# Two heads' softmax sums in one tile, and output tiles transposed on VectorE

### Which function is being tuned?

```python
scores = cap * tanh((q @ k.T) / sqrt(64) / cap)
attn = exp(scores - max) / (sum(exp(scores - max)) + 1e-09)
x = (attn @ v)                      # heads laid side by side: (4*448, 768)
h = x @ w_in                        # (1792, 2048)
g = where(h > 0, h, exp(min(h, 0)) - 1)
out = g @ w_out                     # (1792, 768)
```

### Which lines change?

The sums of two heads go into one tile of 128 partitions: a head's 112 rows are folded to 64 (ScalarE moves one half across partitions, VectorE adds it), the first head of the pair on partitions 0 to 63 and the second on 64 to 127. One pair of matmuls with a block matrix of ones then gives the denominators, one gap later in the order. An output tile is transposed by one VectorE instruction in blocks of 32 x 32, straight from PSUM to `y_rows`; so that its rows come out in order, the loads of q take row c*112+p instead of p*4+c. The output leaves in runs of 32 columns (128 bytes): SyncE's queue stores a batch in four transfers during the stage after the next one begins, and the last batch tile by tile, two of its last tile's four transfers from ScalarE's queue.

```diff
-    q_t = q.rearrange("b h (p c) d -> b h p c d", c=NT)
+    q_t = q.rearrange("b h (c p) d -> b h p c d", c=NT)
-    out_t = out.rearrange("(b p c) m -> b p c m", b=B, c=NT)
+    out_t = out.rearrange("(b i t) (c r j) -> b r i t c j", b=B, t=BLOCKS, r=QUADS, j=BLK)
...
-        y_rows = sb("y_rows", [T, NT, DM])
+        y_rows = sb("y_rows", [P, BLOCKS, CO, BLK])
...
+        def store_batch(eng, m, r):
+            return eng.dma_start(out_t[m, r].rearrange("i t c j -> i (t c) j"),
+                                 y_rows[r * BLK:(r + 1) * BLK, :, :, :].rearrange("i t c j -> i (t c) j"))
+        def store_tile(eng, m, c, r):
+            return eng.dma_start(out_t[m, r, :, :, c], y_rows[r * BLK:(r + 1) * BLK, :, c, :])
...
+                    if b > 1 and 1 <= s <= QUADS:
+                        sp.wait_ge(y_rows_ready, (b - 1) * CO)
+                        store_batch(sp, b - 2, s - 1).then_inc(out_stored, 16)
...
-                for i in range(2):
-                    nc.tensor.matmul(den_ps[:, 0:S], ones_half[i][:, :], sum_hi[i][:, :], start=i == 0, stop=False)
-                    last = nc.tensor.matmul(den_ps[:, 0:S], ones_half[i][:, :], sum_lo[i][:, :],
-                                            start=False, stop=i == 1)
+                nc.tensor.matmul(den_ps[:, 0:S], ones_block[:, :], sum_hi[:, :], start=True, stop=False)
+                last = nc.tensor.matmul(den_ps[:, 0:S], ones_block[:, :], sum_lo[:, :], start=False, stop=True)
...
-            def turn(m, c):
-                for t in range(NT):
-                    last = nc.tensor.transpose(acc_ps[c % 2][0:T, t * P:(t + 1) * P],
-                                               y_cols[c % 2][:, t * T:(t + 1) * T], ident[:, :])
...
+                    gap(b, plan[s][2])
                     if s and s % 2 == 0:
                         denominators(n // 2 - 1)
-                    gap(b, plan[s][2])
...
+            def move_half(n):                                   # ScalarE, every head
+                nc.scalar.copy(fold[mine, :], sums[other, :]).then_inc(half_moved, 1)
-                nc.scalar.copy(sum_hi[n % 2][:, :], sums[:, :]).then_inc(sum_hi_ready, 1)
+                nc.scalar.copy(sum_hi[:, :], fold[:, :]).then_inc(sum_hi_ready, 1)
-                nc.scalar.copy(y_cols[c % 2][:, :], acc_ps[c % 2][:, 0:S]).then_inc(y_copied, 1)
...
+            def add_half(n):                                    # VectorE, every head
+                nc.vector.tensor_add(fold[mine, :], sums[mine, :], fold[mine, :]).then_inc(fold_ready, 1)
-                nc.vector.tensor_sub(sum_lo[n % 2][:, :], sums[:, :],
-                                     sum_hi[n % 2][:, :].bitcast(F32)).then_inc(sum_lo_ready, 1)
+                nc.vector.tensor_sub(sum_lo[:, :], fold[:, :], sum_hi[:, :].bitcast(F32)).then_inc(sum_lo_ready, 1)
...
-                nc.vector.tensor_copy(y_rows[:, :, c * P:(c + 1) * P],
-                                      acc_ps[c % 2][0:T, :].rearrange("p (t c) -> p t c", t=NT)).then_inc(y_rows_ready, 1)
+                nc.vector.transpose(y_rows[:, :, c, :],
+                                    acc_ps[c % 2][:, 0:S].rearrange("p (i t) -> p t i", t=BLOCKS)).then_inc(y_rows_ready, 1)
...
                     if j >= COMPACT and s % 2 == 1:
+                        invert(b, j, 0)
                         invert(b, j, 1)
...
-                    if j >= COMPACT and s % 2 == 0:
-                        invert(b, j, 0)
```

More of the change, by code:

```diff
@@ L46 @@
 GAPS = (
-    [[[("yt", -1), ("h", 0)], [("h", 1)], [("h", 2)]]]
+    [[[("h", 0)], [("h", 1)], [("h", 2)]]]
     + [[[("h", t)], [("h", t + 1)], [("h", t + 2)]] for t in (3, 6, 9, 12)]
@@ L57 @@
 LAST_GAPS = GAPS[:-1] + [[quarters(18, 1), quarters(19, 1), quarters(20, 4) + [("yt", CO - 1)]]]
+BLK = 32
+BLOCKS = S // BLK
+QUADS = P // BLK
 COMPACT = 4
@@ L118, in attention_feed_forward @@
         v_pair = [sb(f"v_pair{i}", [T, NT, 2, D], F32R) for i in range(2)]
-        ones_half = [sb(f"ones_half{i}", [T, P], F32R) for i in range(2)]
+        ones_block = sb("ones_block", [P, P], F32R)
         prob = [sb(f"prob{u}", [T, 2, S]) for u in range(2)]
@@ L123, in attention_feed_forward @@
         prob_lo = [sb(f"prob_lo{u}", [T, 2, S], F32R) for u in range(2)]
-        sums = sb("sums", [T, S])
-        sum_hi = [sb(f"sum_hi{i}", [T, S], F32R) for i in range(2)]
-        sum_lo = [sb(f"sum_lo{i}", [T, S], F32R) for i in range(2)]
+        sums = sb("sums", [P, S])
+        fold = sb("fold", [P, S])
+        sum_hi = sb("sum_hi", [P, S], F32R)
+        sum_lo = sb("sum_lo", [P, S], F32R)
         o_lo = sb("o_lo", [P, S])
@@ L141, in attention_feed_forward @@
         g_lo = sb("g_lo", [P, KF, S], F32R)
-        y_cols = [sb(f"y_cols{i}", [P, S]) for i in range(2)]
-        y_rows = sb("y_rows", [T, NT, DM])
+        y_rows = sb("y_rows", [P, BLOCKS, CO, BLK])
         t_ps = pb("t_ps", [P, 512])
@@ L155, in attention_feed_forward @@
         ones_ready = sem("ones_ready")
-        ones_half_ready = sem("ones_half_ready")
+        ones_block_ready = sem("ones_block_ready")
+        sums_cleared = sem("sums_cleared")
         ident_zero = sem("ident_zero")
@@ L177, in attention_feed_forward @@
         sums_ready = sem("sums_ready")
+        half_moved = sem("half_moved")
+        fold_ready = sem("fold_ready")
         sum_hi_ready = sem("sum_hi_ready")
@@ L203, in attention_feed_forward @@
         g_hi_ready = sem("g_hi_ready")
-        y_copied = sem("y_copied")
-        y_turned = sem("y_turned")
         y_rows_ready = sem("y_rows_ready")
@@ L217, in prob_of @@
         def prob_of(s, u, feed):
-            return prob[u] if feed or s % 2 == 0 else y_rows[:, 2 * u:2 * u + 2, 0:S]
+            if feed or s % 2 == 0:
+                return prob[u]
+            flat = y_rows[:, :, :, :].rearrange("p t c j -> p (t c j)")
+            return flat[0:T, 2 * u * S:2 * (u + 1) * S].rearrange("p (j s) -> p j s", j=2)
         def scores_of(m):
@@ L346, in _ @@
                             weights(b - 1, item)
[L348 to L352, removed]
+            for c in range(CO):
+                sp.wait_ge(y_rows_ready, (B - 1) * CO + c + 1)
+                for r in range(QUADS if c < CO - 1 else QUADS // 2):
+                    store_tile(sp, B - 1, c, r).then_inc(last_stored, 16)
+            sp.wait_ge(last_stored, 16 * QUADS * CO)
+            sp.wait_ge(out_stored, 16 * QUADS * (B - 1))
         @block.tensor
@@ L435, in denominators @@
                     pe.wait_ge(recip_ready, recips_before(p))
-                for i in range(2):
-                    pe.wait_ge(sum_hi_ready, 2 * (p - PAIRS) + i + 1)
-                    nc.tensor.matmul(den_ps[:, 0:S], ones_half[i][:, :], sum_hi[i][:, :], start=i == 0, stop=False)
-                    pe.wait_ge(sum_lo_ready, 2 * (p - PAIRS) + i + 1)
-                    last = nc.tensor.matmul(den_ps[:, 0:S], ones_half[i][:, :], sum_lo[i][:, :],
-                                            start=False, stop=i == 1)
+                pe.wait_ge(sum_hi_ready, p - PAIRS + 1)
+                nc.tensor.matmul(den_ps[:, 0:S], ones_block[:, :], sum_hi[:, :], start=True, stop=False)
+                pe.wait_ge(sum_lo_ready, p - PAIRS + 1)
+                last = nc.tensor.matmul(den_ps[:, 0:S], ones_block[:, :], sum_lo[:, :], start=False, stop=True)
                 last.then_inc(den_done, 1)
@@ L527, in output @@
                     last.then_inc(chunk_done, 1)
-            def turn(m, c):
-                pe.wait_ge(y_copied, m * CO + c + 1)
-                for t in range(NT):
-                    last = nc.tensor.transpose(acc_ps[c % 2][0:T, t * P:(t + 1) * P],
-                                               y_cols[c % 2][:, t * T:(t + 1) * T], ident[:, :])
-                last.then_inc(y_turned, 1)
             def gap(b, items):
@@ L546, in gap @@
                         output(b - 1, item[1], item[2])
[L547 to L551, removed]
                     elif item[0] == "flush":
@@ L571, in _ @@
             pe.wait_ge(ones_ready, 2)
-            pe.wait_ge(ones_half_ready, 2)
+            pe.wait_ge(ones_block_ready, 2)
             transpose_qk(2)
@@ L636, in round_prob, with round_sum @@
                 nc.scalar.copy(prob_hi[u][:, :, :], prob[u][:, :, :]).then_inc(prob_hi_ready, 1)
-            def round_sum(n):
+            def move_half(n):
+                mine, other = (slice(0, D), slice(D, P)) if n % 2 == 0 else (slice(D, P), slice(0, D))
                 act.wait_ge(sums_ready, 3 * (n - H + 1))
-                wait(act, den_done, (n - H) // 2)
-                nc.scalar.copy(sum_hi[n % 2][:, :], sums[:, :]).then_inc(sum_hi_ready, 1)
+                wait(act, sum_lo_ready, (n - H) // 2)
+                nc.scalar.copy(fold[mine, :], sums[other, :]).then_inc(half_moved, 1)
+            def round_sum(p):
+                act.wait_ge(fold_ready, 2 * (p - PAIRS + 1))
+                wait(act, den_done, p - PAIRS)
```

(69 more changed lines are left out.)

### What did one profiled run look like?

How to read it: one execution, slowest core, us unless ns; L and a number is a source line. 1 busy time by engine, 2 the same in 40 slices (tenths; PEclk the granted TensorE clock), 3 DMA queues, 4 the chain that set the end, 5 groups by cost and what they waited for, 6 DMA issues and landing times.

```text
span 709.1 us, 9708 instructions
## 1 busy us (share of the span) xinstructions
PE 695.4 (98%) x3451; PEld 613.9 (87%) x3451; DVE 521.7 (74%) x833; ACT 475.2 (67%) x659; POOL 69.7 (10%) x105
## 2 busy tenths in 40 slices
PE   7999999999999999999999999999999999999997
PEld 5665799888899999999999999999999989999996
DVE  4898999998998888789775978788877774442000
ACT  6999699899877487888877548888876632331000
POOL 4432100001110000001010000001101000000000
PEclk9999999999999999999999999999999999999999
DMA  6356377898688675566566375558574446566542
GB/s 145 78 149 163 125 239 261 258 293 270 214 248 256 212 226 194 172 224 191 179 170 209 112 231 198 159 165 263 166 217 136 170 154 221 211 233 251 209 177 79
DMA packets 120543, 138.79 MB, mean 196 GB/s; under 512 B 70840, under 2 KB 96272, under 8 KB 114352
## 3 DMA queue, kind: packets, MB, share of 16 engines
q1 hardware_dynamic: 116304, 130.93, 57.4%
q0 software_dynamic: 3264, 7.02, 3.4%
q10 hardware_dynamic: 928, 0.23, 0.1%
HBM read 107.39 MB, written 30.76 MB: 195 GB/s over the span
## 4 chain that ended last, share of the span: by engine, by line
PE 84%; DVE 11%; issue 2%; ACT 2%; DMA 1%; SPq 0%; POOL 0%; DVEq 0%; POOLq 0%; ACTq 0%
PE acc_ps L450 19%; PE acc_ps L449 19%; PE acc_ps L451 19%; PE o_ps L401 4%; PE s_ps L380 4%; PE s_ps L386 4%; PE o_ps L422 3%; PE o_ps L426 3%; DVE w_pair L884 2%; PE t_ps L364 2%; DVE prob_lo L765 2%; PE acc_ps L533 2%; DVE e_sb L865 1%; DVE q_los L746 1%; PE den_ps L440 1%
## 5 line engine op out<-in xcount | busy, mean ns | idle before, releaser
L449 PE MATMUL acc_ps<-g_hi,w_pair 128*128 128x448 f32 x384 | 141.0, 367 | 0.0
L450 PE MATMUL acc_ps<-g_lo,w_pair 128*128 128x448 f32 x384 | 140.8, 367 | 0.0
L451 PE MATMUL acc_ps<-g_hi,w_pair 128*128 128x448 f32 x384 | 140.7, 366 | 0.0
L449 PE MATMUL acc_ps<-x_hi,w_pair 128*128 128x448 f32 x379 | 139.7, 369 | 1.0 <-DVE e_sb L865 1.0
L451 PE MATMUL acc_ps<-x_hi,w_pair 128*128 128x448 f32 x379 | 138.8, 366 | 0.0
L450 PE MATMUL acc_ps<-x_lo,w_pair 128*128 128x448 f32 x379 | 138.8, 366 | 0.0
L625 ACT ACTIVATE prob<-s_ps,tanh_scale 112x896 f32<-112x896 f32 x78 | 78.2, 1002 | 20.4 <-PE s_ps L386 20.3
L628 ACT ACTIVATE prob<-prob,cap_sb 112x896 f32<-112x896 f32 x84 | 87.8, 1046 | 2.7
L674 ACT ACTIVATE e_sb<-acc_ps 128x448 f32<-128x448 f32 x64 | 34.6, 541 | 78.9 <-PE acc_ps L451 66.1
L765 DVE TENSOR_TENSOR prob_lo<-prob,prob_hi 112x896 fp32r<-112x896 f32 x72 | 78.1, 1084 | 1.9 <-ACT prob_hi L636 1.6
L449 PEld LDWEIGHTS acc_ps<-x_hi,w_pair 128*128 128x128 f32 x379 | 71.2, 188 | 8.6 <-DVE w_pair L884 1.3
(11 more groups left out here) (90 smaller groups left out, 1088.0 us busy)
## 6 DMA issues: line engine op xcount, KB each, us to landing
w_pair<-w_split SPq DMA_DIRECT2D x48, 768.0 KB, 4.9
w_pair<-w_split SPq DMA_DIRECT2D x36, 1024.0 KB, 5.0
w_split<-w_pair SPq DMA_DIRECT2D x16, 768.0 KB, 5.2
w_split<-w_pair SPq DMA_DIRECT2D x12, 1024.0 KB, 7.8
w_raw<-in_moe_w_in SPq DMA_DIRECT2D x16, 384.0 KB, 3.9
w_raw<-in_moe_w_out SPq DMA_DIRECT2D x12, 512.0 KB, 5.8
qk_nat<-in_q SPq DMA_DIRECT2D x48, 112.0 KB, 3.1
v_nat<-in_v SPq DMA_DIRECT2D x48, 112.0 KB, 3.1
```

Source lines behind the costliest of these rows:

```text
L449: nc.tensor.matmul(acc[:, 0:S], wh, rows_hi(a), start=first and a == 0, stop=False)
L450: nc.tensor.matmul(acc[:, 0:S], wh, rows_lo(a), start=False, stop=False)
L451: last = nc.tensor.matmul(acc[:, 0:S], wl, rows_hi(a), start=False, stop=final and a == blocks[-1])
```

### How fast was the old version?

| | |
|---|---|
| median of 3 runs | 711.68 us (710.56 to 713.41) |
| profiled execution, its time and its span | 710.93 us, 709.1 us |
| busy: TensorE, VectorE, ScalarE, GpSimd | 695.4, 521.7, 475.2, 69.7 us |
| granted TensorE clock | 0.999 |
| SyncE's queue: packets, share of the 16 DMA engines | 116304, 57.4% |
| 36 + 36 denominator matmuls, lines 438 and 440 | 13.2 + 13.3 us busy |
| 96 transposes of output tiles, line 533 | 14.5 us busy |
| 24 copies to `y_cols` (ScalarE), 24 to `y_rows` (VectorE) | 0.531, 0.689 us each |

### Did it help?

The edit saved 1.5% of the run time.

The kernel after takes 700.93 us (700.43 to 701.94), beside 711.82 us for the kernel before: ratio 0.9848, 95% interval 0.9825 to 0.9870, so 10.9 us faster. The profiled execution took 701.04 us, its span is 699.2 us.

A forecast was written before the change was run, and what follows sets the result against it. TensorE was taken to bound the kernel, with VectorE nearly as full in the first feed-forward stage. 15.7 us less 3 less 1 is about 11.5, stated as 10: 701.5 us, range 694 to 711.

The forecast's parts named there:

- TensorE's time, read from starts: Whole kernel: two fewer matmuls save 0.41 us per pair (18), four transposes 0.36 us per tile (23): together 15.7 us.
- VectorE's additions free where it has room, dear where it is full: VectorE gets about 11 us more, free where it has room; first feed-forward stage keeps 1 to 2 of 4.3 us.
- The short stores: Output leaving in 128-byte runs on the weight-fetch queue holds the rings some 5 to 8 us; 1 us taken off.
- way to be slower: Stores hold up weight fetches; TensorE stalls about 10 us in each of three batches: 722 us; slower by over 0.5%: 0.10.
- The end: At the kernel's end a copy and four transposes go (about 1.3 us); the smaller runs take about that back.
- The sum: Whole kernel: 15.7 us less 3 for the first stage less 1 is about 11.5 us faster, stated as 10.

### Why was the prediction right?

**The main cause.** The kernel is faster by 10.9 us (711.82 to 700.93 us, ratio 0.9848, 0.9825 to 0.9870) because TensorE, which has hardly a gap from the second feed-forward stage on, has 132 matmuls and transposes fewer. Three things show it. With each pair's two denominator matmuls issued twice, no other engine's work touched, the kernel went back up to 706.69 us. With the transposes alone moved to VectorE the kernel took 702.03 us, with the sums alone folded 709.86 us, beside 712.53 us before: the transposes carry most. And in the second and third stages the traces of the kernels before and after part at the places of the removed instructions, by what these had held TensorE for.

**TensorE's time, read from starts: right.** The prediction took 0.41 us for each pair and 0.36 us for each tile from the spacing of the starts, not from the listed durations (0.367 us each for overlapping matmuls), and came to 15.7 us. In the second and third stages the two traces part by about 0.4 us at each pair and 0.35 to 0.44 us at each tile: 4.4 and 3.7 us. For the second to fourth stages together the prediction's terms come to 11.4 us, and 10.1 were measured.

**VectorE's additions free where it has room, dear where it is full: right in kind, too small in size.** The prediction let the first feed-forward stage keep 1 to 2 of the 4.3 us that leave TensorE there; in the two traces it kept none and lost 0.5. TensorE's waits there grew by 2.8 us in all, from 3.4 to 6.2 (the sums of those that the two traces list from 74 us to the stage's end), and a stretch at half clock, which the trace of the kernel before doesn't have, took 1.4 more. The longest wait came about as follows. VectorE takes the sums' low part (`sum_lo`) behind a gap's ELU and weight work, and there it is behind: its timeline ahead of the longest wait,

```profile
171.03 0.62 DVE L786 TENSOR_TENSOR sums<-prob 112x448 f32<-112x448 f32 x1
171.57 1.08 DVE L777 TENSOR_TENSOR prob_lo<-prob,prob_hi 112x896 fp32r<-112x896 f32 x1
172.57 1.22 DVE L900 TENSOR_TENSOR w_pair<-w_raw,w_pair 128x1024 fp32r<-128x1024 f32 x1
173.71 0.62 DVE L801 TENSOR_TENSOR sum_lo<-fold,sum_hi 128x448 fp32r<-128x448 f32 x1
```

is without a gap, and TensorE, which had issued the first denominator matmul at 171.67, starts the second at 174.38:

```profile
174.38 0.47 PE L461 MATMUL den_ps<-sum_lo,ones_block 128*128 128x448 f32 x1 [2.27 <-DVE sum_lo L801]
```

Stretches of the kernel after (window, length, busy us of the engines, granted clock, DMA share, GB/s) around it:

```profile
170.40:174.80 4.40, 1.83 (x8) 1.12 (x7) 4.14 (x6) 3.78 (x5) 0.00 (x0) 1.00 1.04 387
174.80:178.10 3.30, 3.30 (x13) 2.91 (x12) 3.20 (x6) 3.19 (x6) 0.57 (x1) 0.50 1.25 281
...
300.00:344.00 44.00, 44.00 (x225) 40.07 (x224) 38.33 (x66) 39.05 (x57) 5.29 (x9) 1.00 0.71 210
```

TensorE was busy for 1.83 of 4.40 us, and then the granted clock was 0.50, its 1.2 GHz level, for 3.4 us: a second loss behind the first. The last line is a stretch of the second stage: the same order of work, VectorE busy for 38 of 44 us, and no wait. The same wait doesn't always bring the half clock. With the denominators issued twice TensorE waited as long at the same place (2.3 us), and its clock stayed at full:

```profile
170.00:174.50 4.50, 1.78 (x8) 1.11 (x7) 4.20 (x7) 3.57 (x5) 0.00 (x0) 1.00 1.02 374
174.50:178.00 3.50, 3.50 (x20) 3.17 (x20) 3.40 (x6) 3.39 (x6) 0.57 (x1) 1.00 1.23 291
```

By the starts of the same matmuls the kernel after falls back by 1.4 us against that trace in this stretch. So at full clock the stage would have kept about 0.9 us (an estimate from these two traces), just under the 1 to 2 us of the prediction.

With 20 us of VectorE's work left out of the first stage, all three waits were gone and the kernel took 695.66 us. With the low part only moved one gap forward in VectorE's order, the kernel took 699.20 us: TensorE's wait for it fell from 4.4 to 1.1 us, waits for other results of VectorE and ScalarE took most of its place (5.1 us of waits there in all, for 6.2), and 3.4 us at half clock stayed. So the full engine is the cause, and the order is the smaller part. How much of the change's gain comes back with room on VectorE isn't settled: with the same 20 us left out the kernel before took 707.82 us, so the change was worth 12.2 us there beside 10.9, and in the profiled execution of the kernel after with that work left out new waits, and 3.4 us at half clock, had come up at the stage's end.

**The short stores: feared for more than they cost.** The prediction took off 1 us, and had as its way to be slower that the 128-byte runs would hold up the weight fetches to 722 us. DMA issues of the kernel after (KB, median us to landing):

```profile
w_pair<-w_split SPq DMA_DIRECT2D x48, 768.0 KB, 5.8
w_pair<-w_split SPq DMA_DIRECT2D x36, 1024.0 KB, 5.4
...
out<-y_rows SPq DMA_DIRECT2D x12, 336.0 KB, 5.1
out<-y_rows SPq DMA_DIRECT2D x22, 56.0 KB, 2.1
```

A store of 2,688 runs lands in 5.1 us, at the low end of the 5 to 8 that the prediction gave it. The weight fetches take 5.8 and 5.4 us in place of 4.9 and 5.0 (768 and 1,024 KB), and TensorE waits for none of them. The twelve long stores lie, four each, in these stretches of the kernel after, and TensorE is busy throughout (same columns as above):

```profile
255.00:315.00 60.00, 60.00 (x303) 54.49 (x302) 50.43 (x86) 47.96 (x71) 2.99 (x5) 1.00 0.71 203
420.00:480.00 60.00, 60.00 (x303) 54.53 (x302) 50.32 (x86) 48.12 (x72) 2.99 (x5) 1.00 0.71 200
580.00:630.00 50.00, 50.00 (x244) 45.42 (x243) 21.98 (x41) 15.50 (x28) 0.00 (x0) 1.00 0.82 241
```

The fetches run three chunks ahead, which leaves room for the longer landing. The Trainium skill (DMA: Bandwidth & Descriptors, section Specifications) asks for transfers of 512 bytes or more for full rate and says that shorter ones are read, modified and written; no run here shows that mechanism, and these stretches show that full rate was not needed.

**The end: a small gain where none was counted.** The prediction had the short runs take back what the copy and the last tile's transposes leave at the end. They took back less: 4.56 us from the last matmul's start to the end, for 5.51.

**The last stage: a loss that the prediction did not count.** With the transposes alone moved the last stage gained 3.9 us, with both parts of the change 2.0. TensorE's steady spacing there is longer with both: 12 matmuls take 2.48 us in the kernel after (690.55 to 693.03),

```profile
690.55 0.37 PE L469 MATMUL acc_ps<-g_hi,w_pair 128*128 128x448 f32 x1
...
693.03 0.37 PE L469 MATMUL acc_ps<-g_hi,w_pair 128*128 128x448 f32 x1
```

and 2.43 us in the kernel before (690.60 to 693.03), at full clock in both:

```profile
690.60 0.36 PE L449 MATMUL acc_ps<-g_hi,w_pair 128*128 128x448 f32 x1
...
693.03 0.36 PE L449 MATMUL acc_ps<-g_hi,w_pair 128*128 128x448 f32 x1
```

Over the stage's some 560 matmuls this is 2.2 us, about what is missing: alone, the two parts of the change gain 3.9 and 0.4 us in this stage.

**The sum: close in part by luck.** The prediction's terms were 11.4 us for the later stages, 1.3 for the first, 1 taken off for the stores and nothing for the end: 11.7 us, written as about 11.5 and then rounded down to 10 without a row for that step. The traces have 10.1, a loss of 0.5, nothing and 1.0, and 0.6 us lost before the first stage, which is in no term: 9.9 us. That last part varies by over 1 us between kernels that are alike there (the kernel after and the one with the low part moved forward), so it's not put down to the change. The errors offset each other; the terms for TensorE's own time are what held.

### What carries over to other kernels?

Price what leaves a gapless TensorE by the starts of its instructions, and expect it back in full where no other engine is near its limit. In a stage where the engine that takes over the work is 95% busy (162.5 of 171 us here), expect little or nothing: there most of what was removed from TensorE came back as waits, and a stretch at half clock can follow such a wait. Moving the late instruction forward in the full engine's order mostly moved the wait here; taking work off that engine removed it.

### What did the runs show of the hardware?

- Steady rows of the same matmul (128 x 448) had two spacings at full clock in the last stage, 202.7 ns and 206.7 ns on average, and a kernel kept one of them for the whole stage. With the change's two parts together, in every variant profiled, it was 206.7; in the kernel before and with either part alone it was 202.7. In the earlier stages, where other instructions come between, both occur in either kernel (averages over 10 us from 202.5 to 206.8 ns in the kernel before). What sets it was not found.
- The block transpose of 128 x 448 float32 from PSUM with a stride took 641 ns, beside 689 ns for the plain copy of 112 x 512. The Trainium skill (VectorE: DVE Perf Modes, section The three transpose paths) says that VectorE transposes within blocks of 32 x 32 only; the kernel agrees in its layout, which lets the store put the blocks in place.
- The length of TensorE's wait did not decide whether half clock followed. In the first feed-forward stage 3.4 us at half clock followed a longest wait of 2.3 us (kernel after), 1.6 us (transposes alone), 1.1 us (low part moved forward) and 1.8 us (kernel after with VectorE relieved), and 6.8 us followed one of 2.3 us (sums alone). The clock stayed at full behind one of 2.3 us (denominators twice) and one of 1.4 us (kernel before).
- Executions of one kernel differ in the clock too. Of ten of the kernel before, those with a mean granted clock of 0.999 or 1.000 took 710.5 to 711.7 us, those with 0.996 or 0.997 took 712.2 to 713.1; where the clock was low in these is not shown. The one profiled here had 0.999 and lies 0.9 us under its kernel's median, while that of the kernel after lies 0.1 us over: so the spans differ by 9.9 us and the medians by 10.9.
